# Sign bits of both heads in one block of a pair's first group, and the preparing passes around it reordered

### What is the reference?

```python
q_bits = (np.einsum('bhsd,dk->bhsk', q, proj) > 0).astype(np.int64)
k_bits = (np.einsum('bhsd,dk->bhsk', k, proj) > 0).astype(np.int64)
powers = 2 ** np.arange(n_bits)
q_bucket = np.sum(q_bits * powers, axis=-1)
k_bucket = np.sum(k_bits * powers, axis=-1)
mask = q_bucket[:, :, :, None] == k_bucket[:, :, None, :]
scores = scale * np.matmul(q, k.transpose(0, 1, 3, 2))
scores = np.where(mask, scores, -1000000000.0)
attn = softmax(scores)            # over the keys
out = np.matmul(attn, v)          # 2 x 8 heads, 768 rows, 64 columns
x = out laid as 1536 x 512
logits = x @ phi                  # phi 512 x 32
```

### What was edited?

The bits of both heads of the next pair are projected in one block at the end of the pair's first group, into two halves of each of two PSUM banks, where before one head's bits stood in the middle of the first group and the other's in the middle of the second. The second head has a staging buffer of its own in all pairs. VectorE stages both heads together, and in those groups stores the outputs of the group before ahead of them. On ScalarE all four rounding passes over keys and queries of the next pair, and the first of the two scalings, now stand in the first group, the second scaling in the second group. Logits and turned outputs stand behind all six transposes of a unit and no longer between the fourth and the fifth.

```diff
--- before.py
+++ after.py
@@ -108,7 +108,7 @@
             region_q1 = at[0]
     vn_odd = sb("vn_odd", [P, 2, TILES, D])
     vn = (vn_even, vn_odd)
-    bits_h1 = nc.alloc_sbuf_tensor_at("bits_h1", [P, HALF], F32R, offset=at[0] + 4 * S)
+    bits_h1 = nc.alloc_sbuf_tensor_at("bits_h1", [P, HALF], F32R, offset=region_x + 4 * (OUT_ALL * P - HALF))
     probs = sb("probs", [P, 2, S])
     pt = sb("pt", [P, 2, 2, S])
     xt = sb("xt", [P, XT, P])
@@ -192,7 +192,7 @@
         ptp = b45
         mb = b67[:, 0:512]
         ox = b67[:, 512:1024]
-        bits_ps = b67[:, :].rearrange("p (r n) -> p r n", r=2)[:, :, 512 - HALF // 2:512]
+        bits_ps = [b67[:, :].rearrange("p (r n) -> p r n", r=2)[:, :, h * HALF // 2:(h + 1) * HALF // 2] for h in range(2)]
 
         def sem(name):
             return ctx.enter_context(nc.semaphore(name))
@@ -250,11 +250,11 @@
         def bits_in(k):
 
             p, r = divmod(k, 3)
-            return (p + 1, r) if r < 2 and p + 1 < PAIRS else None
+            return p + 1 if r == 0 and p + 1 < PAIRS else None
 
         def bits_before(k):
 
-            return 2 + sum(1 for j in range(k) if bits_in(j))
+            return 2 + sum(2 for j in range(k) if bits_in(j))
 
         STEPS = CHUNKS * FT
 
@@ -272,7 +272,7 @@
 
         def bits_of(pair, h):
 
-            return bits_h1 if (pair, h) == (0, 1) else bits
+            return (bits, bits_h1)[h]
 
         def query(par, kind, h, rows=slice(0, P), tiles=slice(0, TILES)):
 
@@ -421,7 +421,8 @@
         def _(pool):
             def scale_bits(pair, h):
                 pool.wait_ge(bits_staged, 2 * pair + h + 1)
-                pool.tensor_scalar(bits[0:D, :], bits[0:D, :].bitcast(F32), MASK, None, ALU.mult).then_inc(bits_scaled, 1)
+                held = bits_of(pair, h)
+                pool.tensor_scalar(held[0:D, :], held[0:D, :].bitcast(F32), MASK, None, ALU.mult).then_inc(bits_scaled, 1)
 
             def low_q(pair, h):
 
@@ -458,7 +459,9 @@
             for p in range(1, PAIRS):
                 for h in range(2):
                     low_k(p, h)
+                for h in range(2):
                     scale_bits(p, h)
+                for h in range(2):
                     low_q(p, h)
                     if h == 0 and p > 1:
                         add_logits(3 * p - 4)
@@ -547,24 +550,43 @@
                 high_q(0, h)
                 first_copy_qa(h)
                 first_query_masks(h)
-            exp_unit(0)
-            for k in range(GROUPS - 1):
+            def first_group():
+                exp_unit(0)
+                for u in range(4):
+                    exp_unit(u + 1)
+                    copy_pt(u)
+                for h in range(2):
+                    high_k(1, h)
+                    high_q(1, h)
+                scale_q(1, 0)
+
+            def group(k):
                 u = 4 * k
+                p, r = divmod(k, 3)
+                early = r == 0 and p + 1 < PAIRS
                 exp_unit(u + 1)
+                if early:
+                    high_k(p + 1, 0)
                 exp_unit(u + 2)
+                if early:
+                    high_q(p + 1, 0)
                 copy_pt(u)
-                if k:
-                    copy_ot(k - 1)
-                if bits_in(k):
-                    high_k(*bits_in(k))
+                copy_ot(k - 1)
                 copy_pt(u + 1)
                 exp_unit(u + 3)
                 copy_pt(u + 2)
                 exp_unit(u + 4)
                 copy_pt(u + 3)
-                if bits_in(k):
-                    high_q(*bits_in(k))
-                    scale_q(*bits_in(k))
+                if early:
+                    high_k(p + 1, 1)
+                    high_q(p + 1, 1)
+                    scale_q(p + 1, 0)
+                if r == 1 and p + 1 < PAIRS:
+                    scale_q(p + 1, 1)
+
+            first_group()
+            for k in range(1, GROUPS - 1):
+                group(k)
             u = UNIT_ALL - 4
             exp_unit(u + 1)
             exp_unit(u + 2)
@@ -714,12 +736,10 @@
                                          ALU.mult, ALU.subtract).then_inc(q_lo[h], 1)
 
             def stage_bits(pair, h):
-                dve.wait_ge(bits_done, 2 * pair + h + 1)
-                if (pair, h) == (1, 0):
-                    dve.wait_ge(masks_in[0], 64)
-                elif pair:
-                    dve.wait_ge(masks_in[1 - h], 64 * (pair + h))
-                dve.tensor_scalar(bits_of(pair, h)[:, :].rearrange("p (r n) -> p r n", r=2), bits_ps, 0.0, bit_shift,
+                dve.wait_ge(bits_done, 2 * pair + 2 if pair else h + 1)
+                if pair:
+                    dve.wait_ge(masks_in[h], 64 * pair)
+                dve.tensor_scalar(bits_of(pair, h)[:, :].rearrange("p (r n) -> p r n", r=2), bits_ps[h], 0.0, bit_shift,
                                   ALU.is_gt, ALU.add).then_inc(bits_staged, 1)
 
             def denominators(g):
@@ -816,17 +836,20 @@
                 u = 4 * k
                 copy_pt(u)
                 row_max(u + 3)
-                if bits_in(k):
-                    stage_bits(*bits_in(k))
                 copy_pt(u + 1)
                 row_max(u + 4)
                 copy_pt(u + 2)
+                if k and bits_in(k):
+                    keep_output(k - 1)
                 copy_pt(u + 3)
+                if bits_in(k):
+                    for h in range(2):
+                        stage_bits(bits_in(k), h)
                 row_max(u + 5)
                 row_max(u + 6)
                 denominators(k)
                 inverses(k)
-                if k:
+                if k and not bits_in(k):
                     keep_output(k - 1)
             u = UNIT_ALL - 4
             copy_pt(u)
@@ -997,24 +1020,26 @@
 
         @block.tensor
         def _(pe):
-            def take_bits(pair, h, k=None):
-
-                r = 2 * pair + h
+            def take_bits(pair, h):
+
                 pe.wait_ge(q_loaded[h], 16 * (pair + 1))
                 pe.wait_ge(k_loaded[h], 16 * (pair + 1))
-                if r:
-                    pe.wait_ge(bits_staged, r)
-                if k:
-                    pe.wait_ge(ot_copied, k)
-                    if k > 1:
-                        pe.wait_ge(x_stored, k - 1)
                 for g in range(4):
                     side, a = divmod(g, 2)
                     for half in range(2):
                         rows, first = slice(D * half, D * half + D), a * HALF + half * (HALF // 2)
-                        ins = pe.matmul(bits_ps[32 * g:32 * g + 32, half, :], proj32[rows, :],
+                        ins = pe.matmul(bits_ps[h][32 * g:32 * g + 32, half, :], proj32[rows, :],
                                         raw[rows, 1 - side, h, first:first + HALF // 2], start=True, stop=True)
                 ins.then_inc(bits_done, 1)
+
+            def next_bits(k):
+
+                pe.wait_ge(bits_staged, bits_before(k))
+                if k:
+                    pe.wait_ge(ot_copied, k)
+                    pe.wait_ge(x_stored, k)
+                for h in range(2):
+                    take_bits(bits_in(k), h)
 
             def scores(u):
                 p, h, t = unit(u)
@@ -1033,16 +1058,15 @@
                     ins = pe.matmul(dst, qt[par][:, t, SECOND, h, :], key(par, SECOND, h, cols=cols), start=False, stop=True)
                 ins.then_inc(s_ready, 1)
 
-            def turn_probs(u, parts=(0, 1)):
+            def turn_probs(u):
                 _, h, _ = unit(u)
-                for a in parts:
-                    if a == 0:
-                        pe.wait_ge(exp_done, u + 1)
+                pe.wait_ge(exp_done, u + 1)
+                for a, tiles in enumerate((range(4), range(4, TILES))):
                     if 0 < u < UNIT_ALL - 2:
                         pe.wait_ge((pt_a, pt_b)[a], u)
                     elif u == UNIT_ALL - 1:
                         pe.wait_ge((pt_a, pt_b)[a], u - 1)
-                    for t in (range(4), range(4, TILES))[a]:
+                    for t in tiles:
                         ins = pe.transpose(turned(u)[:, t * P:(t + 1) * P], probs[:, h, t * P:(t + 1) * P], ident[:, :])
                     ins.then_inc(pt_written, 1)
 
@@ -1073,7 +1097,7 @@
                     pe.wait_ge(x_stored, g)
                 else:
                     pe.wait_ge(c_phi, 16)
-                pe.wait_ge(bits_staged, bits_before(g + 2))
+                pe.wait_ge(bits_staged, bits_before(g + 1))
                 for n in tiles:
                     ins = pe.matmul(turned_logits(n), xt[:, n % XT], phi8[:, p, :, :].rearrange("p h s -> p (h s)"),
                                     start=True, stop=True)
@@ -1093,6 +1117,7 @@
             pe.wait_ge(c_proj, 16)
             take_bits(0, 0)
             warm_up(9)
+            pe.wait_ge(bits_staged, 1)
             take_bits(0, 1)
             scores(0)
             warm_up(9)
@@ -1107,15 +1132,14 @@
                     weigh(k - 1)
                 scores(u + 3)
```

(7 more changed lines are left out.)

### What does the profiler show before the change?

The page is one execution under the profiler, slowest core; times in us unless marked ns, Lnnn a source line. Parts: engine busy times, 40 slices in busy tenths (PEclk is TensorE's granted clock), DMA queues, the critical chain, the costliest instruction groups (busy, mean ns, idle before and its releaser), DMA issues.

```text
span 453.8 us, 8752 instructions
## 1 busy us (share of the span) xinstructions
PE 440.0 (97%) x3067; PEld 335.4 (74%) x3067; DVE 343.0 (76%) x717; ACT 355.4 (78%) x654; POOL 163.2 (36%) x244
## 2 busy tenths in 40 slices
PE   8899999999999999999999999889999999999996
PEld 7778777887777878777887434355788888888885
DVE  2767777867867877777766576389999899979991
ACT  6687887987979879788775155198999999989961
POOL 3252461633625434255001010034455455535530
PEclk9999999999999999999999999989999999999999
DMA  8216529256284371752964999930000200020002
GB/s 308 78 36 201 209 52 346 54 145 251 45 290 131 88 308 36 246 178 49 400 243 187 382 417 419 420 125 0 0 3 1 94 0 2 0 93 1 0 2 92
DMA packets 23803, 67.32 MB, mean 148 GB/s; under 512 B 2768, under 2 KB 11856, under 8 KB 18640
## 3 DMA queue, kind: packets, MB, share of 16 engines
q1 hardware_dynamic: 23472, 66.60, 41.0%
q10 hardware_dynamic: 288, 0.16, 0.1%
HBM read 58.10 MB, written 3.15 MB: 135 GB/s over the span
## 4 chain that ended last, share of the span: by engine, by line
PE 90%; DMA 4%; DVE 3%; ACT 1%; issue 1%; SPq 0%; POOL 0%; DVEq 0%; ACTq 0%; POOLq 0%
PE b L1064 15%; PE b L1046 14%; PE b L1265 10%; PE b L1266 10%; PE b L1267 10%; PE b L1032 10%; PE b L1033 7%; DMA ring_b<-in_w 4%; PE b L1183 3%; PE b L1252 2%; PE b L1078 2%; PE b L1015 2%; PE b L1089 2%; PE b L1083 1%; PE b L1291 1%
## 5 line engine op out<-in xcount | busy, mean ns | idle before, releaser
L513 ACT ACTIVATE probs<-b,st 128x768 f32<-128x768 f32 x96 | 94.7, 987 | 23.3 <-DVE st L789 21.9
L478 POOL TENSOR_TENSOR uu<-uu,sq 128x256 f32<-128x256 f32 x94 | 69.2, 757 | 105.0 <-ACT uu L630 105.0
L786 DVE TENSOR_REDUCE st<-b 128x1 f32<-128x768 f32 x96 | 91.3, 951 | 11.9 <-PE b L1033 11.9
L1046 PE MATMUL b<-const,probs 128*128 128x128 f32 x576 | 83.1, 274 | 1.6 <-ACT pt L524 1.6
L1265 PE MATMUL b<-woh,gh 128*128 128x512 f32 x192 | 75.7, 394 | 0.0
L1266 PE MATMUL b<-wol,gh 128*128 128x512 f32 x192 | 75.4, 393 | 0.0
L1032 PE MATMUL b<-kt,qt 96*128 96x384 f32 x192 | 74.5, 388 | 0.5 <-ACT probs L513 0.5
L1046 PEld LDWEIGHTS b<-const,probs 128*128 128x128 f32 x576 | 66.2, 140 | 10.5 <-issue 6.1
L798 DVE COPY pt<-b 128x256 f32<-128x256 f32 x96 | 40.5, 422 | 41.8 <-PE b L1046 25.6
L524 ACT ACTIVATE pt<-b 128x512 f32<-128x512 f32 x96 | 57.2, 596 | 16.9 <-PE b L1064 9.2
L1033 PE MATMUL b<-kt,qt 128*128 128x384 f32 x192 | 65.0, 339 | 0.0
(11 more groups left out here) (132 smaller groups left out, 737.7 us busy)
## 6 DMA issues: line engine op xcount, KB each, us to landing
ring<-in_w SPq DMA_DIRECT2D x16, 1024.0 KB, 9.6
ring_b<-in_w SPq DMA_DIRECT2D x9, 1024.0 KB, 8.3
raw<-in_k SPq DMA_DIRECT2D x16, 384.0 KB, 3.7
raw<-in_q SPq DMA_DIRECT2D x16, 384.0 KB, 4.2
ring_n<-in_w SPq DMA_DIRECT2D x4, 1024.0 KB, 11.6
wo_raw<-in_w_out SPq DMA_DIRECT2D x4, 1024.0 KB, 11.3
win<-in_w_in SPq DMA_DIRECT2D x4, 1024.0 KB, 12.3
ring_x<-in_w SPq DMA_DIRECT2D x3, 1024.0 KB, 9.6
```

The lines of the kernel that those rows point to most:

```text
L478: ins = pool.tensor_tensor(uu[:, r, cols], uu[:, r, cols], sq[:, r, cols], ALU.mult)
L513: act.activation(probs[:, h].rearrange("p (a n) -> p a n", a=2), score[h][:, :].rearrange("p (a n) -> p a n", a=2)[:, :, 0:HALF], ACT.Exp, ...
L786: dve.tensor_reduce(neg, score[h][:, :].rearrange("p (a n) -> p a n", a=2)[:, :, 0:HALF], AX.XY, ALU.max, negate=True).then_inc(max_done, 1)
L1046: ins = pe.transpose(turned(u)[:, t * P:(t + 1) * P], probs[:, h, t * P:(t + 1) * P], ident[:, :])
```

### What were the times without the change?

| | before |
|---|---|
| median of 3 runs | 454.74 us (453.58 to 454.8) |
| the profiled execution, its own time | 455.62 us |
| its span in the profile | 453.8 us |
| TensorE matmul busy | 440.0 us (97%) |
| ScalarE busy | 355.4 us (78%) |
| VectorE busy | 343.0 us (76%) |
| GpSimd busy | 163.2 us (36%) |
| chain that ended last | TensorE 90%, DMA 4%, VectorE 3%, ScalarE 1% |
| granted TensorE clock, mean | 0.995 |

### What happened to the run time?

The kernel now needs 0.84% more time.

The change made the kernel slower: 458.67 us median of 5 runs (457.6 to 459.5) against 454.8 us of 5 runs before (453.58 to 455.03). The ratio is 1.0084, with a 95% interval of 1.0061 to 1.0107, so 3.9 us lost.

The account below looks back on a forecast made before the run. TensorE was taken to bound the changed stretch. Saving 0.4 us in each of seven pairs gives near 2.8 us, less 0.3 us for tight joints: 454.74 - 2.5, so 452.2 us, range 449.5 to 456.5.

Parts of the forecast that it names:

- That TensorE bounds the stretch: In the changed stretch, TensorE's matmuls show no idle time in the pairs and the chain of waits runs on it.
- That one block of bits saves 0.4 us a pair: TensorE, end of a pair's first group: both heads' bits cost about 0.95 us instead of 1.36 us, near 2.8 us over seven pairs.
- That whole turns cost and give nothing: TensorE's turn of the probabilities: six transposes without logits in between remove no matmul, so given nothing.
- That ScalarE's 11.0 us in a group of 10.2 us are lent by its neighbours: First group of a pair: ScalarE holds 11.0 us of work, TensorE needs about 10.2 us; neighbouring groups must lend the surplus.
- That the start of the next group hides the three last passes and both stagings, with 0.4 us to spare: Group behind the bits: 2.74 us of weighing hides these, some 0.4 us spare before the turn; no stall or a small one.
- The way to the other side: Late row maxima and 2.5 us of passes stall TensorE 1 us in each of seven groups: 459 us; slower by over 0.3%: 0.23.

### Why was the prediction wrong?

It forecast 452.2 us, and the change took 458.67 us. The main cause of the loss is one placement on ScalarE. In the first group of a pair the change puts two rounding passes over the next pair's keys and queries ahead of ScalarE's copy of the turned probabilities, on which TensorE's next turn waits. TensorE then stands still 0.65 us in the first group of each of six pairs. With only the queries' pass moved behind the copy, the kernel took 454.14 us instead of 458.67 us, and the stall was gone. With both passes put ahead of the copy in the kernel before, and nothing else changed, it took 467.23 us instead of 454.67 us (the kernel before, median of 21 runs). A second, smaller cause is on VectorE: with only one row maximum moved back ahead of the stagings, the changed kernel took 456.69 us.

**That TensorE bounds the stretch.** Right before the change. Its matmuls followed one another without idle time in the pairs, and the chain of waits stayed on it.

**That one block of bits saves 0.4 us a pair.** Right in size. With both stalls taken away by reordering, a pair's three groups take 10.26, 9.30 and 9.44 us. The bits cost 0.96 us, where before they cost 2 x 0.67 us, and the kernel takes 452.45 us (ratio to before 0.996). The last group gives 0.13 us back (9.44 against 9.31 us before), so a pair's period falls by 0.27 us. The gain was there in the changed kernel too, under a larger loss. The Trainium skill, "TensorEngine Tiling (Array Packing)", section Key Properties, says that a change of tiling mode drains TensorE. The trace agrees: the first score matmul (96 rows) behind the small tiles of the bits takes 0.37 us, and 0.18 us where it follows six whole transposes without a wait. Before the change it took 0.38 us behind six transposes too (at 92.44 us), but there its weight load had waited 0.17 us for an exponential.

The prediction took that 0.38 us for a restart that stands there in any case, and counted none for the bits. After the change the same place without bits takes 0.18 us. So it was partly luck that the sum came out. With both stalls gone the block takes 0.81 us and not 0.95 us, and the matmul behind it 0.37 us, against 0.27 us at the same place of the next group.

**That whole turns cost and give nothing.** Right as far as the rows show. The last pair, with whole turns and no preparing, has groups of 9.29 us after and 9.31 us before.

**That ScalarE's 11.0 us in a group of 10.2 us are lent by its neighbours.** This is the step that failed. The prediction summed ScalarE's work over the group, found that it was too much by 0.8 us, and then followed only the end of the group and the start of the next. It never priced the two passes at the start of the group against their own deadline. Work can be lent to a neighbour only if no one waits for what stands behind it. ScalarE begins the group's first exponential when VectorE delivers a row maximum, and idles 1.15 us for it in both kernels, in a pair's first group. No pass placed behind that exponential can use this idle time. ScalarE's timeline of the kernel before, in the first group of a pair, shows what is free between there and the copy (start us, duration us; a bracket gives the idle time before):

```profile
74.20 0.99 ACT L513 ACTIVATE probs<-b,st 128x768 f32<-128x768 f32 x1 [1.15 <-DVE st L789]
...
75.26 0.99 ACT L513 ACTIVATE probs<-b,st 128x768 f32<-128x768 f32 x1
...
76.86 0.60 ACT L524 ACTIVATE pt<-b 128x512 f32<-128x512 f32 x1 [0.51 <-PE b L1064]
77.35 0.38 ACT L530 ACTIVATE xt<-b 128x256 f32<-128x256 f32 x1
77.61 0.84 ACT L491 ACTIVATE kt<-raw 128x768 fp32r<-128x768 f32 x1
```

The copy waited 0.51 us for the weighing to free its buffer. Two passes that each push the next start by 0.74 us want 1.48 us. One fits, nearly, and two don't. The copy starts 2.66 us behind the group's first exponential before the change (76.86 - 74.20), 2.68 us with the keys' pass alone ahead of it, where there is no stall, and 3.42 us with both. Before the change the keys' pass stood behind the copy of the outputs, where it took time in which ScalarE would have waited for the next turn.

**That the start of the next group hides the three last passes and both stagings, with 0.4 us to spare.** Wrong, though close. VectorE stages two heads (0.61 us each) ahead of a row maximum that used to come first, exponentials and copy move back with it, and the turn in the middle group waits 0.22 us. ScalarE's three passes, the other half of this step, were in time: ScalarE had been idle for 0.79 us when that row maximum came.

```profile
85.39 0.99 ACT L516 ACTIVATE probs<-b,st 128x768 f32<-128x768 f32 x1 [0.79 <-DVE st L809]
```

With that row maximum ahead of the stagings the kernel took 456.69 us instead of 458.67 us, and the middle group 9.30 us instead of 9.64 us. The small VectorE instruction behind that row maximum took 0.47 us, where it mostly takes 0.16 us. How the rest of the 0.4 us that the prediction had to spare went was not taken apart.

**The way to the other side.** The prediction named late exponentials and a late copy that stall TensorE 1 us in each of seven groups, at 459 us, close to what was measured. That it came close is partly luck. It looked for the stall in the group behind the bits alone, where it was 0.22 us. The late row maxima that it named were the reason there, but the passes that it named beside them were in time. The larger stall stood in the group before, and there were six such pairs and not seven.

The two reorderings together take 6.2 us off the changed kernel. Their effects alone, 4.5 and 2.0 us, add up to 6.5 us, the same within the runs' spread.

### What carries over to other kernels?

A sum of an engine's work over a period says whether it can keep up, and not whether it will be in time. For every instruction that is moved ahead of one on which the bounding engine waits, take from the rows the earliest start (what releases the instruction ahead of it) and the latest end, and ask whether the moved work fits between. Idle time on the near side of a wait is of no use to what stands behind it. Here one pass, which moves what stands behind it by 0.74 us, fitted, and the second made TensorE stand still 0.65 us each time, while the same pass, one copy and one output later in the order, was free.

### What did the runs show of the hardware?

**A small VectorE instruction took two to four times as long beside one kind of GpSimd instruction.** The instruction behind each row maximum (128x2, two operands in SBUF) takes 161 ns in the median and up to 665 ns. In the kernel after, 28 of the 96 take over 300 ns, and every one of these overlaps one of GpSimd's subtractions that leave the remainders of keys or queries. The other 68 take 160 to 170 ns. In the last group of a pair after the change it stands beside GpSimd's remainders of the queries. VectorE and GpSimd in the timeline of the kernel after:

```profile
93.90 0.59 DVE L809 SCALAR_TENSOR_TENSOR st<-st 128x2 f32<-128x2 f32 x1
...
103.34 0.16 DVE L809 SCALAR_TENSOR_TENSOR st<-st 128x2 f32<-128x2 f32 x1
```

```profile
93.75 2.10 POOL L432 TENSOR_TENSOR qt<-raw,qt 64x256 fp32r<-64x256 f32 x3 [3.07 <-ACT raw L505]
```

It ends at 94.49 us, some 0.02 us behind the end of the first of GpSimd's three (0.72 us from 93.75 us). It is the one ahead of the group's first exponential, which starts at 94.52 us. That fits the 0.13 us which this group takes over one without preparing (9.43 against 9.30 us), and which stayed when both reorderings were made. With both rounding passes put early in the kernel before, it is also 0.43 us of what made TensorE's wait longer in a pair's second group (1.08 against 0.64 us). All this is read from the rows. No run took GpSimd's work away, so the cause is not shown by an experiment. The Trainium skill, "SBUF — State Buffer", section "SBUF: two separate sides", states that VectorE with two inputs in SBUF and GpSimd take a shared pair of ports in turn, each for a whole instruction. The lengths beside the subtractions agree with that. Beside GpSimd's scaling of the bits (1.16 us, one input from SBUF) they do not: the same VectorE instruction took 0.16 us there after the change (at 86.26 us) and 0.20 us before (at 81.03 us).

**The first warm-up matmuls are shorter after the change.** The 9 warm-up matmuls between the first two blocks of bits, at the start of the program, take 2.21 us in the kernel after and in its three reordered versions. They take 3.40 us in the kernel before and 4.06 us in that kernel with the passes put early. The granted clock reads 1.00 in these stretches of both. Before and after, in the chain of each (start us, duration us, what):

```profile
5.68 0.90 PE b L1015 x16
6.57 3.40 PE b L1089 x18
```

```profile
5.78 0.56 PE b L1031 x16
6.34 2.21 PE b L1113 x18
```

This is 1.2 us of the 1.6 us by which the second weighing comes earlier (33.87 against 35.48 us). Each kernel was profiled in one execution, so whether this goes with the kernel or with the execution is not shown, and the cause stays open. It also means that of the 2.2 us by which the kernel with both reorderings is faster than the one before (454.67 to 452.45 us), the pairs account for about 6 x 0.27 = 1.6 us, and the start can hold the rest.
